# First matrix product of the second mixture with seven block products of 2x2 blocks, on one core

### What does this kernel compute?

```python
# 1. attention with local window and bias: q, k, v of (2, 8, 768, 64) -> x (1536, 512)
# 2. first mixture: x = x + gate * expert(x), the expert of each token picked by argmax (8 experts)
# 3. second mixture, on x2, the result of 2:
N, D, E, F = (1536, 512, 4, 1024)
p = domain_probs / (domain_probs.sum(-1, keepdims=True) + 1e-09)
out = np.zeros((N, D), dtype=np.float32)
for e in range(E):
    h = np.maximum(x @ w1[e], 0.0)
    out += p[:, e:e + 1] * (h @ w2[e])
```

### Which lines change?

The first product of a unit, w1 (512 x 512) with x2, is cut into 2x2 blocks: two halves of the 512 inputs and two halves of the 512 hidden features for w1, and two halves of the inputs and two halves of the tokens for x2 (token tile p pairs with tile p + 6). Seven products of sums and differences of blocks take the place of eight. A step is now three pairs of tiles (768 tokens), there are two steps in a unit, and each product moves 384 columns instead of 512. Some products are accumulated in the bank of another, others are copied out by ScalarE and added by VectorE. The second product has the same matmuls as before, in six output tiles of a step on two banks instead of four tiles of a block on four. The sums of w1 are made anew for each unit on VectorE, those of x2 once. Six tiles of x2 instead of four are prepared before the first matmul. The raw halves of w1 and w2 have one buffer instead of two. X isn't set to zero; the first unit writes it instead of adding to it.

The diff, cut to its core ("..." stands for what is left out; of removed lines only a few are shown):

```diff
-        x2_hi = over_at("x2_hi", [P, KD, N], F32R, RING_AT)
-        x2_lo = over_at("x2_lo", [P, KD, N], F32R, RING_AT + 4 * KD * N)
-        raw = [raw0[:, :, :], at(ringf, 2 * KD * N, (8, 512), "")]
+        NPAIR = NT // 2
+        PW = 2 * 7 * 2 * P
+        xs = over_at("xs", [P, NPAIR, 2, 7, 2, P], F32R, RING_AT)
+        xs_all = over_at("xs_f", [P, NPAIR * PW], F32, RING_AT)
+        xs_f = at(xs_all, 0, (NPAIR, 2, 7, 2 * P), "")
+        w1s = over_at("w1s", [P, 2, 7, 2, 256], F32R, SHARED_AT + 4 * 8192)
+        w1f = at(over_at("w1f", [P, 2 * 7 * 512], F32, SHARED_AT + 4 * 8192), 0, (2, 7, 2, 256), "")
...
+        h_hi = over_at("h_hi", [P, 4, 2 * HT], F32R, AREA_AT)
+        h_lo = [over_at(f"h_lo{c}", [P, 2 * HT], F32R,
+                        AREA_AT + 4 * (8 * HT + 2 * HT * c) if c < 2 else SHARED_AT + 4 * (TMP_AT + 4 * HT + 2 * HT * (c - 2)))
+                for c in range(4)]
...
+        TILES = [t for p in range(NPAIR) for t in (p, p + NPAIR)]
+        PAIR_BANK = ((4, 1), (5, 2), (6, 7), (6, 7), (1, 2), (4, 5))
+        def tile_bank(k):
+            return PAIR_BANK[k // 2][k % 2]
+        XI = {"P1": 0, "P2": 1, "P4": 2, "P5": 3, "P6": 4, "P7": 5, "P3": 6}
+        WI = {"P1": 0, "P2": 1, "P3": 2, "P5": 3, "P6": 4, "P7": 5, "P4": 6}
+        ITEMS = [(p, f) for p in ("P1", "P2", "P7", "P6", "P4", "P5", "P3") for f in range(2)]
+        BANK = {"P1": 0, "P6": 0, "P5": 0, "P3": 0, "P2": 1, "P7": 2, "P4": 2}
+        LOCAL = (3, 4, 5, 0, 1, 2)
+        def token_tile(b, k):
+            return 3 * b + LOCAL[k] if LOCAL[k] < 3 else NPAIR + 3 * b + LOCAL[k] - 3
+        def by_unit(m, half, each, k):
+            return m * (2 * each) + (half * each + k)
+        def by_step(m, half, b, each, k):
+            return m * (4 * each) + ((2 * half + b) * each + k)
...
+            for u in range(1, NU):
+                sp.wait_ge(w1_lo, 4 * u)
+                load_raw1(u)
+                sp.wait_ge(w2_lo, 2 * u)
+                load_raw2(u)
...
+                for k in range(NT):
+                    if k >= 4:
+                        pool.wait_ge(x2_sum_done, k - 3)
+                    pool.indirect_dma_start(yg[:, k % 4, :], None, ys_d[0:rows, :],
+                                            bass.IndirectOffsetOnAxis(slot_i[:, TILES[k]:TILES[k] + 1], 0)).then_inc(yg_ld[k % 4], 16)
...
-            for t in range(NT):
-                pool.wait_ge(x2_tr, t + 1)
-                pool.memset(X[:, t, :], 0.0).then_inc(x_zero, 1)
...
+            def w1_high(m, half, j):
+                if j == 0:
+                    act.wait_ge(raw1_ld, by_unit(m, half, 16, 16))
+                if j == 2:
+                    act.wait_ge(t_made, by_unit(m, half, 4, 4))
+                    act.activation(w1s[:, 0, 3:7, :, :].rearrange("p a k f -> p (a k f)"),
+                                   w1f[:, 1, 3:7, :, :].rearrange("p a k f -> p (a k f)"), ACT.Copy).then_inc(w1_hi, 1)
+                else:
+                    i, rows, f0 = {0: (0, 0, 0), 1: (1, 2, 0), 3: (2, 2, 256)}[j]
+                    act.activation(w1s[:, 0, i, :, :], raw1[:, rows:rows + 2, f0:f0 + 256], ACT.Copy).then_inc(w1_hi, 1)
...
+            def x2_high(p):
+                u, v = PAIR_BANK[p]
+                act.wait_ge(x2_tr, 2 * p + 1)
+                act.activation(xs[:, p, 0, 0:2, :, :].rearrange("p a k c -> p (a k c)"), ps[:, u, :], ACT.Copy).then_inc(x2_hi, 1)
+                act.wait_ge(x2_tr, 2 * p + 2)
+                act.activation(xs_f[:, p, 1, 3, :], ps[:, v, 0:256], ACT.Copy).then_inc(x2_hi, 1)
+                act.activation(xs[:, p, 0, 2, :, :].rearrange("p k c -> p (k c)"), ps[:, v, 256:512], ACT.Copy).then_inc(x2_hi, 1)
+            def s_high(p):
+                act.wait_ge(s_made, p + 1)
+                act.activation(xs[:, p, 0, 3:7, :, :].rearrange("p a k c -> p (a k c)"),
+                               xs_f[:, p, 1, 3:7, :].rearrange("p a c -> p (a c)"), ACT.Copy).then_inc(s_hi, 1)
+            def step(m, half, b, inserted=None):
+                def copy(item, slot, f):
+                    act.wait_ge(prod, by_step(m, half, b, 14, item + f + 1))
+                    act.activation(part[:, slot, f, :], ps[:, 3 * f + BANK[ITEMS[item][0]], 0:HT], ACT.Copy).then_inc(copied, 1)
+                def hidden(src, c, second):
+                    act.activation(h_hi[:, c, second * HT:second * HT + HT], src, ACT.Relu).then_inc(hd_hi, 1)
+                for f in range(2):
+                    copy(0, 0, f)
+                wait(act, m2y, by_step(m, half, b, 6, 0))
+                for f in range(2):
+                    act.wait_ge(added, by_step(m, half, b, 6, 1 + f))
+                    hidden(part[:, 0, f, :], f, 0)
+                if inserted:
+                    inserted()
+                for f in range(2):
+                    copy(4, 1, f)
+                for f in range(2):
+                    act.wait_ge(hd_lo, by_step(m, half, b, 8, 1 + f))
+                    copy(6, 0, f)
+                for f in range(2):
+                    act.wait_ge(added, by_step(m, half, b, 6, 3 + f))
+                    hidden(part[:, 0, f, :], f, 1)
+                for f in range(2):
+                    act.wait_ge(added, by_step(m, half, b, 6, 5 + f))
+                    hidden(part[:, 1, f, :], 2 + f, 1)
+                for f in range(2):
+                    act.wait_ge(prod, by_step(m, half, b, 14, 13 + f))
+                    hidden(ps[:, 3 * f, 0:HT], 2 + f, 0)
             def m2_units(m, first, last):
                 for half in range(2):
...
+                    begin = first and not half
+                    for j in range(2):
+                        w2_high(m, half, j)
+                    if begin:
+                        step(m, half, 0, lambda: x2_high(3))
+                        s_high(3)
+                        x2_high(4)
+                        x2_high(5)
+                        s_high(4)
+                        s_high(5)
+                    else:
+                        step(m, half, 0)
+                    step(m, half, 1)
+                    if not (last and half):
+                        for j in range(4):
+                            w1_high(m + half, 1 - half, j)
+            x2_high(0)
+            x2_high(1)
+            s_high(0)
+            x2_high(2)
+            s_high(1)
+            s_high(2)
...
+            def w1_sum(m, half, j):
+                b11, b12 = raw1[:, 0:2, 0:256], raw1[:, 0:2, 256:512]
+                b21, b22 = raw1[:, 2:4, 0:256], raw1[:, 2:4, 256:512]
+                t1, t2, t3, t4 = (w1f[:, 1, 3 + i, :, :] for i in range(4))
+                if j == 0:
+                    dve.wait_ge(raw1_ld, by_unit(m, half, 16, 16))
+                out_, a, b = ((t3, b22, b12), (t1, b12, b11), (t2, b22, t1), (t4, b21, t2))[j]
+                t_step(dve.tensor_tensor(out_, a, b, ALU.subtract), by_unit(m, half, 4, j + 1))
+            def w1_low(m, half, j):
+                dve.wait_ge(w1_hi, by_unit(m, half, 4, j + 1))
+                if j == 2:
+                    dve.tensor_tensor(w1s[:, 1, 3:7, :, :].rearrange("p a k f -> p (a k f)"),
+                                      w1f[:, 1, 3:7, :, :].rearrange("p a k f -> p (a k f)"),
+                                      w1s[:, 0, 3:7, :, :].rearrange("p a k f -> p (a k f)").bitcast(F32), ALU.subtract).then_inc(w1_lo, 1)
+                else:
+                    i, rows, f0 = {0: (0, 0, 0), 1: (1, 2, 0), 3: (2, 2, 256)}[j]
+                    dve.tensor_tensor(w1s[:, 1, i, :, :], raw1[:, rows:rows + 2, f0:f0 + 256], w1s[:, 0, i, :, :].bitcast(F32),
+                                      ALU.subtract).then_inc(w1_lo, 1)
...
+            w1_low(0, 0, 2)
+            w1_low(0, 0, 3)
+            def x2_sum(k):
+                t = TILES[k]
+                dve.wait_ge(yg_ld[k % 4], 16 * (k // 4 + 1))
+                dve.scalar_tensor_tensor(X[:, t, :], yg[:, k % 4, :], gate[:, t:t + 1], X[:, t, :], ALU.mult, ALU.add).then_inc(x2_sum_done, 1)
+            def x2_low(p):
+                u, v = PAIR_BANK[p]
+                a11, a12, a22 = ps[:, u, 0:256], ps[:, u, 256:512], ps[:, v, 256:512]
+                s1, s2, s3, s4 = (xs_f[:, p, 1, 3 + i, :] for i in range(4))
+                def then(ins, j):
+                    ins.then_inc(s_step, 1)
+                    dve.wait_ge(s_step, 3 * p + j)
+                dve.wait_ge(x2_hi, 3 * p + 1)
+                dve.tensor_tensor(xs[:, p, 1, 0:2, :, :].rearrange("p a k c -> p (a k c)"), ps[:, u, :],
+                                  xs[:, p, 0, 0:2, :, :].rearrange("p a k c -> p (a k c)").bitcast(F32), ALU.subtract).then_inc(x2_lo, 1)
+                dve.wait_ge(x2_hi, 3 * p + 3)
+                dve.tensor_tensor(xs[:, p, 1, 2, :, :].rearrange("p k c -> p (k c)"), a22,
+                                  xs[:, p, 0, 2, :, :].rearrange("p k c -> p (k c)").bitcast(F32), ALU.subtract).then_inc(x2_lo, 1)
```

(220 more changed lines are left out.)

125 lines of the change are left out of this document (32 added, 93 removed).

### What did one profiled run look like?

One profiled execution on the slowest core, in us unless ns is written; L12 is line 12 of the kernel. 1 busy time (PEld: TensorE's weight loads), 2 busy tenths in 40 slices (PEclk: granted clock), 3 DMA queues, 4 the chain that ended last, 5 costly groups with the idle time before them and its releaser, 6 DMA issues.

```text
span 798.6 us, 10063 instructions
## 1 busy us (share of the span) xinstructions
PE 762.5 (95%) x3934; PEld 636.9 (80%) x3935; DVE 378.6 (47%) x756; ACT 257.7 (32%) x454; POOL 47.8 (6%) x98
## 2 busy tenths in 40 slices
PE   3999998799996899999999999999999999999998
PEld 2899888588884688888888888888888888888886
DVE  5766665798995644423423323332432332332222
ACT  2556555498894212212212201211221221211000
POOL 3100100121001500000000000000000000000000
PEclk9999999799999799999999999999999999999999
DMA  9569961799971730200110020020020000000111
GB/s 154 103 152 269 265 184 36 255 399 391 392 281 52 229 116 1 106 0 1 53 53 1 1 105 1 1 105 0 0 105 0 0 0 0 0 0 0 53 53 53
DMA packets 86938, 79.23 MB, mean 99 GB/s; under 512 B 50801, under 2 KB 56945, under 8 KB 86898
## 3 DMA queue, kind: packets, MB, share of 16 engines
q1 hardware_dynamic: 81538, 71.32, 28.3%
q0 software_dynamic: 1600, 5.24, 2.1%
q10 hardware_dynamic: 3760, 2.14, 0.9%
HBM read 70.30 MB, written 8.39 MB: 99 GB/s over the span
## 4 chain that ended last, share of the span: by engine, by line
PE 92%; DVE 3%; DMA 2%; ACT 1%; issue 1%; POOL 0%; DVEq 0%; SPq 0%; POOLq 0%
PE ps L1572 33%; PE ps L1585 33%; PE ps L1504 11%; PE ps L1328 3%; PE ps L1353 2%; PE ps L1352 2%; PE ps L1337 2%; PE ps L1308 1%; PE ps L1369 1%; PE ps L1361 1%; PE ps L1479 1%; PE ps L1552 1%; DVE X L972 1%; DVE ql L932 1%; PE ps L1473 1%
## 5 line engine op out<-in xcount | busy, mean ns | idle before, releaser
L1585 PE MATMUL ps<-W,h_hi 128*128 128x512 f32 x768 | 236.5, 389 | 0.0
L1572 PE MATMUL ps<-x_hi,W 128*128 128x512 f32 x768 | 196.2, 391 | 1.5 <-DVE x_lo L1253 1.5
L866 ACT ACTIVATE h_hi<-ps 128x512 fp32r<-128x512 f32 x96 | 57.4, 598 | 428.4 <-PE ps L1572 428.4
L1572 PEld LDWEIGHTS ps<-x_hi,W 128*128 128x128 f32 x768 | 144.3, 189 | 31.6 <-issue 1.9
L1585 PEld LDWEIGHTS ps<-W,h_hi 128*128 128x128 f32 x768 | 144.1, 188 | 30.0
L1272 DVE SCALAR_TENSOR_TENSOR h_lo<-ps,h_hi 128x512 fp32r<-128x512 f32 x96 | 66.4, 691 | 180.8 <-ACT h_hi L866 180.8
L1286 DVE SCALAR_TENSOR_TENSOR X<-ps,prn,X 128x512 f32<-128x512 f32 x96 | 72.1, 751 | 167.0 <-PE ps L1585 167.0
L1585 PE MATMUL ps<-W,h_lo 128*128 128x512 f32 x384 | 149.4, 389 | 0.0
L1572 PE MATMUL ps<-x_lo,W 128*128 128x512 f32 x384 | 103.5, 392 | 0.0
L1572 PEld LDWEIGHTS ps<-x_lo,W 128*128 128x128 f32 x384 | 72.6, 189 | 15.3
L1585 PEld LDWEIGHTS ps<-W,h_lo 128*128 128x128 f32 x384 | 72.1, 188 | 14.9
(11 more groups left out here) (163 smaller groups left out, 680.8 us busy)
## 6 DMA issues: line engine op xcount, KB each, us to landing
ring<-in_moe_w SPq DMA_DIRECT2D x32, 1024.0 KB, 11.8
shared<-in_moe_w SPq DMA_DIRECT2D x8, 1024.0 KB, 11.3
raw<-in_moe_w SPq DMA_DIRECT2D x8, 1024.0 KB, 9.8
X<-in_k SPq DMA_DIRECT2D x16, 192.0 KB, 4.3
shared<-in_q SPq DMA_DIRECT2D x16, 192.0 KB, 4.2
X<-in_v SPq DMA_DIRECT2D x16, 192.0 KB, 2.9
x_d<-X SPq DMA_DIRECT2D x8, 384.0 KB, 3.2
X<-x_d SPq DMA_DIRECT2D x2, 1536.0 KB, 16.5
```

The costliest lines, as they stand in the source:

```text
L866: act.activation(h_hi[:, s % 4, :], ps[:, s % 4, :], ACT.Relu).then_inc(m2hi, 1)
L1572: mm = pe.matmul(ps[:, fb, :], W[half][:, wp, c, fb * P:(fb + 1) * P], x2[xp][:, c, b * 512:(b + 1) * 512], start=(x == 0 and c == 0), sto ...
L1585: mm = pe.matmul(ps[:, 4 + tt, :], hh_[hp][:, c, tt * P:(tt + 1) * P], W[half][:, wp, 4 + c, :], start=(x == 0 and c == 0), stop=(x == 2 a ...
```

### What were the times without the change?

| | before |
|---|---|
| time, median of 3 runs | 800.66 us (800.18 to 812.08) |
| time of the profiled execution | 800.31 us |
| its span | 798.6 us |
| PE busy | 762.5 us (95%), 3934 instructions |
| PEld busy | 636.9 us (80%) |
| DVE busy | 378.6 us (47%) |
| ACT busy | 257.7 us (32%) |
| POOL busy | 47.8 us (6%) |
| share of PE in the chain that ended last | 92%; its lines L1572 and L1585 have 33% each |

### What was predicted before the run?

The prediction took the second mixture to be bound by TensorE, busy all the time at 2.4 GHz. It summed 800.7 - 28 (shorter first product) + 11 (start) + 1.5 (steps) = 785 us, range 777 to 796.

### What happened to the run time?

Change in run time: -2.3%.

| | before | after |
|---|---|---|
| time, median | 800.18 us (798.9 to 812.08, 5 runs) | 782.05 us (781.14 to 792.88, 5 runs) |
| ratio to before, 95% interval | | 0.9772 (0.9756 to 0.9789) |
| PE busy, matmuls and transposes | 762.5 us, x3934 | 749.1 us, x4127 |
| PEld busy | 636.9 us | 666.0 us |
| DVE busy | 378.6 us | 475.8 us |

The change makes the kernel 2.3% faster. The ratio leaves out the slow execution of each kernel, 812.08 us before and 792.88 us after, and the latter is the profiled one: its span of 790.7 us is some 11 us above those of the changed kernel's other executions.

The account below looks back on a forecast made before the run.

Parts of the forecast that it names:

- 12.5 us of losses: Second mixture: 11 us at the start (5, 2, 3 and 1 us) plus 1.5 us for 16 steps.
- The main cause: First product, second mixture: 384-column matmuls at 172 ns replace 512-column ones at 225 ns; eight units give back 28 us.
- The rival in the prediction: Products: 183 ns per matmul gives back only 13 us, 16 waits of 0.8 us cost 13; 812 us, no own chance.
- The start: Start of second mixture: six tiles, four dependent sums and a bigger split per pair delay the first matmul 5 us.
- The first step that failed: After the first product: waits of 2 us, outputs squeezed 3 us, lower clock 1 us, 16 steps 1.5 us.
- 2 us of waiting after two products: Start of second mixture: TensorE waits 2 us for tiles 7 and 8 behind VectorE's queue.
- 3 us in the first outputs: First outputs of second mixture: the rest of x2 squeezes them, 3 us.
- 1 us for the clock: Start of second mixture: work runs partly at the lower clock, 1 us.
- 0.1 us in each of 16 steps: Steps of second mixture: VectorE and ScalarE have room, so 0.1 us is allowed for each step, 1.5 us together.
- The second step that failed: Ahead of the second mixture: sums of x2 taken to begin at 259.1 us as before, with no loss counted there.

### Why was the prediction right, and where its terms missed?

The forecast was 785 us (777 to 796), 28 us of gain from the first product less 12.5 us of losses; measured were 782.05 us.

**The main cause, as forecast.** The kernel is bound by TensorE in the second mixture, where 100 us held 444 matmuls and no idle time, and the first product got shorter by its columns: 1344 matmuls of 384 columns in place of 1152 of 512. The estimate was 172 ns for one (225 less 128 columns at 2.4 GHz); the trace has 173.8 ns (84 in 14.60 us), and 226.7 ns for one of 512. That makes 1152 x 226.7 - 1344 x 173.8 = 27.6 us. The run that settles it put an eighth product of the same size back and left everything else changed: 815.1 us, 33.1 us more (192 x 173.8 ns is 33.4) and 1.8% slower than before the change. So leaving out one product in eight is the whole gain, and the rest of the change costs some 15 us: eight products of 384 columns take 5.8 us more than the old matmuls did (1536 x 173.8 ns against 1152 x 226.7 ns), and 8.9 us are the losses below.

**The rival in the prediction.** A straight line between 98 ns for a weight load with 128 columns and 225 ns with 512 would have given 183 ns, and waits of 0.8 us in each step were to come on top. The trace has 173.8 ns, and with 256 columns (the products of the third pair of tiles left out) 125.6 ns, against 140 ns on that line. Of the waits none came but one of 0.4 us: behind the first product TensorE has no other idle time. From 512 to 384 columns a matmul loses 52.9 ns, 0.41 ns a column, as the higher of the clock's two levels gives (1 / 2.4 GHz = 0.417 ns); from 384 to 256 it loses 48.2 ns. Weight loads stayed hidden at 384, although they were recorded at 189 ns, longer than the distance of two matmuls: they overlap each other and the matmuls, so their recorded length is no bound.

The Trainium skill, "TensorE: Matmul & The Clock Gate", section "Back-to-back issue gap", gives columns / 2.4 plus 2.5 ns for isolated matmuls at full clock, and 131 ns at 512 columns for a sustained stream of pairs of load and matmul. This trace agrees with the first in its slope from 512 to 384 columns (52.9 ns; 128 / 2.4 is 53.3); the fixed part here is 13.4 ns at 512 columns (226.7 - 213.3) and 13.8 ns at 384, and 226.7 ns is far from 131. The measurement decides for this kernel.

**The start, right in size, with a more tangled reason.** Forecast was 5 us later for the first product, counted from the first sum of x2, for six tiles instead of four and four dependent sums in each pair. Measured: 13.1 us instead of 8.0, so 5.1 us. How much of that is VectorE's order stays open. With all six sums moved ahead of the splits the first product came 1.3 us earlier and the end not at all (782.0 us). Three things stood against the new order: the fifth gather needs a buffer that the first sum frees, and VectorE waited 1.4 and 0.8 us for gathers; ScalarE, whose own order was left as it was, stood 4.2 us for block sums before it copied the third pair, 2.4 us after that pair was transposed; and the next transposes need the sum of the eighth tile, which came 19.6 us after the first sum instead of 18.9, since VectorE's splits stand ahead of it either way. More gather buffers and another order of ScalarE weren't tried.

**The first step that failed: the waits after the start.** Forecast were 2 us of waiting after two products, 3 us in the first outputs, 1 us for the clock, and 0.1 us in each of 16 steps, 7.5 us. Measured is 0.4 us of idle time in the outputs. The queue of VectorE was as long as feared: the sum of the eighth tile ended at 281.38 us, 5.8 us after the first product began, while 24 matmuls at full clock take 4.2 us. But the wait did not show, because those two products themselves were slow: they took 5.8 us up to the next transposes at 281.40 us. The forecast added the wait and the low clock, and in the kernel they are the same 1.6 us. That slow beginning was no new cost either: before, the first 12 matmuls took 4.5 us up to the next transposes, against 2.7 us at full clock, so 1.8 us were lost then and 1.6 us now, both with a granted clock of 0.6 to 0.7 in the mean over the stretch, after a time in which TensorE had been idle for the most part (busy for 4.5 of 15.2 us before, and 6.3 of 23.0 us now, from the last matmul of the first mixture on). In the steps the output matmuls take 16.36 us instead of 16.32, so 0.6 us in all. The two stretches with their granted clock (the third figure from the end), the kernel before first, then the one with eight products:

```profile
267.12:271.60 4.48, 4.48 (x12) 3.54 (x13) 1.88 (x3) 0.00 (x0) 3.42 (x4) 0.61 0.62 171
275.59:281.40 5.81, 5.81 (x25) 5.81 (x26) 5.71 (x10) 4.56 (x6) 0.44 (x2) 0.71 0.14 45
```

**The second step that failed: everything ahead of the first sum was taken as unchanged.** It came 3.4 us later (262.50 us instead of 259.09; 2.9 us in the trace of another execution, with the same program up to there). Of that 2.2 us are the first gather, with 6.0 us from its issue to the sum that reads it instead of 3.8: the next unit's 1 MB load, which before waited for eight sums of x2, now starts when the split of w1 frees its buffer, 0.1 us ahead of the gather. With that load held back until six tiles were summed, the gather took 3.6 us and the kernel 780.1 us, 2.0 us less (1 to 2 us, given the spread of the executions). The other 1.2 us (0.7 us in that other trace) are in the issue of the gather. About 0.5 us of it is ScalarE: it finished a split of 2048 columns of w1 (1.92 us) before it copied the last result of the first mixture out, at 253.13 us, though TensorE was done at 252.64. The remaining 0.7 us had arisen by the last matmul of the first mixture; in the other trace they are 0.2 us, so most of them can be what executions differ by.

The Trainium skill, "DMA: Bandwidth & Descriptors", section "Issuing engines are not separate DMA queues", says that transfers issued from different engines run on the same 16 DMA engines and interleave. The traces agree: from the gather's issue to the sum the 16 DMA engines were busy for 80% of the time at 274 GB/s with the load of SyncE beside GpSimd's gather (6.0 us), and for 34% at 108 GB/s without it (3.6 us).

**The sum as measured**, by spans (798.6 and about 779.9 us): +3.4 us ahead of the first sum, +5.1 us up to the first product, and from there to the end 504.3 us (779.9 - 275.6) instead of 531.5 (798.6 - 267.1), -27.2 us; together -18.7 us. The changed kernel's own profiled execution, 11 us longer as it was ahead of the second mixture, has 504.5 us from the first product to the end (790.7 - 286.2), so that term doesn't hang on a comparison of two programs. The forecast had losses of 12.5 us, the traces have 3.4 + 5.1 + 0.4 = 8.9; an unforeseen 3.4 us and an overrated 7 us left it 3 us too high. The two misses have opposite signs, so it is partly luck that the forecast came this close.

### What carries over to other kernels?

Where TensorE has no idle time, price a change by columns: fewer columns pay one for one as long as the matmuls stay long enough (here 384 columns and weight loads of 128), less the 13 to 14 ns that each further matmul has besides, even when there are more of them and the two helper engines get 97 and 69 us more work. Put back what was saved, with all else changed: one run then tells gain and overhead apart (here -33 and +15 us). A load that waits for something else than before moves, and the trace should be read for what that load now meets, above all a small gather that everything waits for.

### What was unexpected of the hardware?

- The distance of matmuls falls with their columns down to 384 at 0.41 ns a column, with 13.4 ns besides at 512 and 13.8 at 384; at 256 columns it is 18.9 ns besides (125.6 - 106.7).
- A gather from memory that took 3.6 to 3.8 us from its issue to the sum that reads it took 5.9 to 6.0 us with a 1 MB load issued 0.1 us ahead of it.
- A first product that starts earlier isn't worth its full lead: started 1.8 us earlier, its first 24 matmuls took 6.9 instead of 6.0 us. The granted clock began at 0.50 in both and stayed there longer in the first, though TensorE had been busy about as much before: 6.5 of 21.1 us, against 6.3 of 23.0 us. Why it rose later after the first product wasn't tested.
